# Linear attention, MLP and gated attention in one kernel: earlier loads in the first chunk, another hand-over between the phases, another unit order in the last batch

## The diff under test

In the first chunk, the queries of the second batch are loaded as soon as the first chunk's token sums are done, all eight early weight pieces are loaded ahead of that, and ScalarE splits four pieces where it split two before the MLP. GpSimd takes two of the key subtractions, from a copy of the maxima. Dummy matmuls (`keep_clock`) stand in TensorE's stream before the first MLP. In every chunk, the items from `kmaxT` to `qsub0` come half a step later. Between the phases, the low parts of the first y come before the ninth chunk's results leave, the tail of y comes straight from `ysb`, the first four projections have banks of their own, and the first batch's gates are computed in between its units. In the last batch, the second pair's units run in the order 4 to 8, 0 to 3; the output tiles 2, 3, 4 come ahead of the last sums, and the last split is made in two halves.

```diff
+        LAST_UNITS = [*range(SUBS[1][0], NS), *range(SUBS[1][0])]
+        WEIGH_LAST = {7: [(0, 0, 0), (0, 0, 1)], 12: [(0, 1, 0), (0, 1, 1)], 17: [(1, 1, 0), (1, 1, 1)], 21: [(1, 0, 0), (1, 0, 1)]}
+        OUT_LAST, OUT_AT = [2, 3, 4, 0, 1], {20: [0], 21: [1, 2]}
-        STEPS_LAST = UNITS + 6
+        STEPS_LAST = UNITS + 5
...
         def bank0(i):
-            return (i + 1) % 2
+            return (OB[0], OB[1], TB[:, 0:512], TB[:, 512:1024])[i] if i < 4 else bank((i + 1) % 2)
...
-        HALF = dict(zip(ORDER, (3, 4, 5, 6, 7, 8, 9, 10, 11, 12, 13, 14,
+        HALF = dict(zip(ORDER, (3, 4, 6, 7, 8, 9, 10, 11, 11, 12, 13, 14,
...
-        PIECES_AT = {0: [2, 3], 1: [4, 5], 3: [6, 7], 5: [8, 9], 7: [10, 11], 9: [12, 13], 11: [14, 15]}
+        PIECES_AT = {0: [4, 5], 1: [6, 7], 3: [8, 9], 5: [10, 11], 7: [12, 13], 9: [14, 15]}
...
                     load_v(st)
-                    load_q(st)
                     if not first:
+                        load_q(st)
                         move_tokens(c)
...
-            for n in range(EARLY - 2):
+            for n in range(EARLY):
                 load_piece(n)
             sp_.wait_ge(xn_t, CT)
             load_k((0, 1))
+            need(sp_, "x_mm", (0, 0), NT)
+            load_q((0, 1))
             store_tail((0, 0))
-            for n in range(EARLY - 2, EARLY):
-                load_piece(n)
...
-            sp_.dma_start(y_in[:, :, CW:S], first_y(slice(CW, S))).then_inc(y_tl, 16)
...
+            pool.wait_ge(ktop_a, 1)
+            for t in (3, 4):
+                need(pool, "ksub_v", (0, 0), t)
+                top = ktop[0][0 : ROWS[t], :].rearrange("p (h d) -> p h d", h=H)
+                pool.tensor_tensor(k_tile(t), k_tile(t), top, ALU.subtract).then_inc(sems["ksub_v"], 1)
...
-            split_out((0, 7), 0, 1)
+            split_out((0, 7), 0, 1, SECOND, 1)
+            split_out((0, 7), 0, 1, FIRST, 2)
...
+            act.wait_ge(kmax_h, 1)
+            act.copy(ktop[0][:], hb[1][:]).then_inc(ktop_a, 1)
             for s in ("ksub0", "ksub1", "qsub0", "qsub1"):
                 step(s, START)
-            high_piece(0)
-            high_piece(1)
+            for n in range(4):
+                high_piece(n)
...
                 if st is not None:
                     hidden(st, 0)
+                else:
+
+                    for kt in range(KT):
+                        dve.wait_ge(y0hi_a, kt + 1)
+                        dve.tensor_tensor(Y[0][1][:, kt, 0:CW], y_in[:, kt, 0:CW], plain(Y[0][0][:, kt, 0:CW]), ALU.subtract).then_inc(y0lo_v, 1)
                 y_leaves(c)
...
+                    if first and n < 3:
+                        gates(st, 0, n)
...
-            for part in range(3):
-                gates((0, 0), 0, part)
             batch((0, 0), first=True)
...
+            def keep_clock(n, dst):
+
+                for _ in range(n):
+                    pe.matmul(dst[:, 3 * P : 4 * P], ident[:], ident[:], start=True, stop=True)
+
             pe.wait_ge(const_g, 2)
             pe.wait_ge(const_v, 4)
             START = (0, 0)
+            keep_clock(24, yb[1])
             step("kmaxT", START)
+            keep_clock(6, yb[1])
             step("kbc", START)
+
+            pe.matmul(hb[1][:], ones[:], kmx[0][:], start=True, stop=True).then_inc(kmax_h, 1)
+            keep_clock(10, yb[1])
...
+            keep_clock(12, yb[1])
             need(pe, "kv_v", START, 2)
...
+            need(pe, "x_v", START, 1)
+            keep_clock(40, yb[3])
...
             for i, f in enumerate(ORDER0):
                 what, x = f
-                if i >= 2:
+                if i == 4:
+                    need(pe, "y_v", (PAIRS, 0), KT)
+                if i >= 6:
                     evacuated((0, 0), 0, ORDER0[i - 2])
...
-            for t in range(NT):
-                if t == 0:
-                    need2(pe, "osb_a", (0, 6), 0, NT)
-                if t == 4:
-                    need2(pe, "osb_a", (0, 7), 0, 1)
-                output((0, 7), 0, t, SC[:, t % 4, :])
+            for i in (3, 4):
+                output_last(i)
```

More of the change, by code:

```diff
@@ L285, in weighed, with unit, order_of, out_bank_last @@
         def weighed(n, first, last):
-            own = [(w, 0) for w in WEIGH.get(n, [])] if n < UNITS or last else []
+            if last:
+                own = [(w, 0) for w in WEIGH_LAST.get(n, [])]
+            else:
+                own = [(w, 0) for w in WEIGH.get(n, [])] if n < UNITS else []
             return own + ([] if first else [(w, -1) for w in WEIGH.get(n + UNITS, [])])
-        def unit(n):
-            return n // NS, n % NS
+        def unit(n, turn):
+            return n // NS, LAST_UNITS[n - NS] if turn and n >= NS else n % NS
         def half_of(s):
             return 0 if s < SUBS[0][1] else 1
-        def order_of(w):
-            return 4 * w[0] + 2 * w[1] + w[2]
+        def order_of(w, turn):
+            return 4 * w[0] + 2 * (1 - w[1] if turn and w[0] else w[1]) + w[2]
+        FIRST, SECOND = slice(0, CHUNK[0]), slice(CHUNK[0], S)
+        def out_bank_last(i):
+            return SC[:, (2, 3, 0, 1, 2)[i], :]
         def mine(m):
@@ L607, in batch @@
                     out_stores(st, -1)
-            sp_.wait_ge(y0lo_v, KT + 1)
+            for o in y_out:
+                sp_.wait_ge(o, 16 * (B + 3))
+            sp_.wait_ge(y0lo_v, KT)
             load_y((0, 0), 1)
@@ L616, in _ @@
             batch((0, 7), more=False)
[L617 removed]
+            out_stores((0, 7), 0, OUT_LAST)
             sp_.wait_ge(o_out[0], 16 * (3 * B + 1))
@@ L719, in batch @@
                         u, shift = lagging(n, 2, first, last)
-                        scale(st, shift, u)
-                        scale(st, shift, u + 1)
+                        scale(st, shift, u, last and shift == 0)
+                        scale(st, shift, u + 1, last and shift == 0)
                     if more and 5 <= n < 5 + 2 * KT:
@@ L850, in fill_hi, with output, low_half @@
                     output(st, shift, x, src)
[L852 to L858, removed]
+            def output(st, shift, i, src, order=range(NT)):
+                t = order[i]
+                need2(act, "out_mm", st, shift, i + 1)
+                per = (3, 2)[i % 2] * 16
+                act.wait_ge(o_out[i % 2], st[0] * (2 * per) + ((st[1] + shift) * per + (i // 2 + 1) * 16))
+                act.copy(osb[i % 2][0 : ROWS[t], :], src[0 : ROWS[t], :]).then_inc(sems["osb_a"], 1)
+            def low_half(st, shift, w, turn):
                 p, h, e = w
-                need2(act, "o_mm", st, shift, order_of(w) + 1)
+                need2(act, "o_mm", st, shift, order_of(w, turn) + 1)
                 act.copy(otmp[:, e, 0 : CHUNK[h]], OB[e][HD:P, 0 : CHUNK[h]]).then_inc(sems["otmp_a"], 1)
@@ L867, in split_out, with split_half @@
                 act.copy(OT[0][:, g, 0:S], OF[:, g, :]).then_inc(sems["othi_a"], 1)
+            def split_half(st, cols, sums):
+                need2(act, "osum_v", st, 0, sums)
+                act.copy(OT[0][:, 1, cols], OF[:, 1, cols]).then_inc(sems["othi_a"], 1)
             def gate_exp(st, shift):
@@ L894, in batch @@
                         split_out(st, -1, 1, first)
+                    if n == 0 and first:
+                        gate_exp(st, 0)
                     if n == 11 and not last:
@@ L898, in batch @@
                         split_out(st, 0, 0, first)
+                    if last and n == 19:
+                        split_half(st, SECOND, 6)
             for kt in range(KT):
@@ L916, in _ @@
             batch((0, 7), last=True)
-            split_out((0, 7), 0, 1, False)
-            for t in range(NT):
-                output((0, 7), 0, t, SC[:, t % 4, :])
+            split_half((0, 7), FIRST, 8)
+            for i in range(1, NT):
+                output((0, 7), 0, i, out_bank_last(i), OUT_LAST)
         @block.vector
@@ L1203, in over_sum, with masked @@
                 ins.then_inc(sems["rrec_v"], 1)
-            def masked(st, n, first):
-                s = unit(n)[1]
+            def masked(st, n, first, last):
+                s = unit(n, last)[1]
                 w = keys_of(s)
                 need2(dve, "s_mm", st, 0, n + 1)
-                if lagging(n, NS, first, False):
+                if last and n >= NS:
+                    need2(dve, "p_t", st, 0, s + 1)
+                elif lagging(n, NS, first, False):
                     u, shift = lagging(n, NS, first, False)
@@ L1218, in masked, with add_halves @@
                     m = mask[:, CW - w : CW]
-                dve.tensor_tensor_reduce(to, score_bank(n), m, -1.0, 3.0e38, ALU.add, ALU.min, nmax[:, n : n + 1]).then_inc(sems["nmax_v"], 1)
-            def add_halves(st, shift, w, first):
+                dve.tensor_tensor_reduce(to, score_bank(n, last), m, -1.0, 3.0e38, ALU.add, ALU.min, nmax[:, n : n + 1]).then_inc(sems["nmax_v"], 1)
+            def add_halves(st, shift, w, first, turn):
                 p, h, e = w
```

(59 more changed lines are left out.)

94 lines of the change are left out of this document (48 added, 46 removed).

## The program it belongs to

```python
def _attn_ref(q, k, v):                      # q, k, v: (8, 8, 576, 64)
    q_s = softmax(q, axis=-1)                # exp(q - max) / (sum + 1e-9)
    k_s = softmax(k, axis=2)                 # over the 576 tokens
    kv = np.einsum('bhsd,bhse->bhde', k_s, v)
    return np.einsum('bhsd,bhde->bhse', q_s, kv)

def _moe_ref(x, g_ln, w_ch1, w_ch2):         # x: (8, 576, 512), w: 512x2048, 2048x512
    mu = np.mean(x, axis=-1, keepdims=True)
    var = np.mean((x - mu) ** 2, axis=-1, keepdims=True)
    xn = (x - mu) / np.sqrt(var + 1e-06) * g_ln
    return x + np.maximum(xn @ w_ch1, 0.0) @ w_ch2

def _moe2_ref(x, w_gate, wq, wk, wv, wo):    # 4 experts of width 64, top 2
    logits = x @ w_gate
    topk = ...                               # the two largest of four
    w = softmax over the two chosen logits
    for e in range(4):
        q, k, v = x @ wq[e], x @ wk[e], x @ wv[e]
        a = causal softmax of q @ k.T / 8
        ye = a @ v @ wo[e]
        out += (w of e where e was chosen, else 0) * ye
    return out
```

## Baseline

| What | us |
|---|---|
| Time, median of 3 runs | 1351.04 (1349.72 to 1351.27) |
| The profiled execution | 1352.02, span 1350.0 |
| PE (matmul) busy | 1275.5, 94% |
| DVE busy | 695.5, 52% |
| ACT busy | 462.7, 34% |
| POOL busy | 241.9, 18% |

### Profiler output for the unedited kernel

How to read it: one execution, slowest core, us unless ns; L and a number is a source line. 1 busy time by engine, 2 the same in 40 slices (tenths; PEclk the granted TensorE clock), 3 DMA queues, 4 the chain that set the end, 5 groups by cost and what they waited for, 6 DMA issues and landing times.

```text
span 1350.0 us, 19776 instructions
## 1 busy us (share of the span) xinstructions
PE 1275.5 (94%) x7312; PEld 1073.6 (80%) x7312; DVE 695.5 (52%) x1801; ACT 462.7 (34%) x1031; POOL 241.9 (18%) x264
## 2 busy tenths in 40 slices
PE   3679999999999999999999999996899999999986
PEld 3568888888888888888888888886788898888875
DVE  5636355455454464563553233115667766676652
ACT  3344131121121222212211111212566666666663
POOL 1322100000000000000000000113554544652321
PEclk9889999999999999999999999999799999999997
DMA  8452440531621612702701302303102102200111
GB/s 168 123 112 67 117 83 11 135 59 26 139 40 35 146 23 69 126 9 70 133 4 32 94 15 68 90 0 93 47 19 71 50 23 71 71 17 21 36 36 35
DMA packets 257228, 87.27 MB, mean 65 GB/s; under 512 B 200048, under 2 KB 245104, under 8 KB 257136
## 3 DMA queue, kind: packets, MB, share of 16 engines
q1 hardware_dynamic: 252448, 84.85, 26.9%
q10 hardware_dynamic: 4688, 1.18, 0.6%
HBM read 49.29 MB, written 19.92 MB: 51 GB/s over the span
## 4 chain that ended last, share of the span: by engine, by line
PE 88%; DVE 4%; issue 3%; ACT 1%; DMA 1%; POOL 1%; SPq 1%; ACTq 0%; POOLq 0%; DVEq 0%
PE hb L1284 29%; PE yb L1364 28%; PE sc L1284 15%; PE ob L1501 4%; PE tb L1483 4%; PE pa L1301 3%; PE sc L1470 3%; PE pa L1292 1%; DVE pt_lo L1245 1%; DMA vsb<-in_v_dram 1%; POOL prob L710 1%; ACT pt_hi L887 1%; DMA ksb<-in_k_dram 0%; DMA qx<-in_q_dram 0%; PE pa L1313 0%
## 5 line engine op out<-in xcount | busy, mean ns | idle before, releaser
L1084 DVE SCALAR_TENSOR_TENSOR hid_lo<-hb,hid_hi 128x512 fp32r<-128x512 f32 x144 | 99.6, 691 | 413.4 <-ACT hid_hi L781 413.4
L781 ACT ACTIVATE hid_hi<-hb 128x512 fp32r<-128x512 f32 x144 | 86.0, 598 | 636.7 <-PE hb L1284 636.1
L1364 PE MATMUL yb<-hid_hi,w_hi 128*128 128x512 f32 x576 | 230.2, 400 | 7.3 <-DVE hid_lo L1084 7.3
L1284 PE MATMUL hb<-xn_hi,w_hi 128*128 128x512 f32 x576 | 228.3, 396 | 0.0
L1364 PE MATMUL yb<-hid_hi,w_lo 128*128 128x512 f32 x576 | 225.4, 391 | 0.0
L1364 PE MATMUL yb<-hid_lo,w_hi 128*128 128x512 f32 x576 | 225.1, 391 | 0.0
L1284 PE MATMUL hb<-xn_lo,w_hi 128*128 128x512 f32 x576 | 224.5, 390 | 0.0
L1284 PE MATMUL hb<-xn_hi,w_lo 128*128 128x512 f32 x576 | 224.5, 390 | 0.0
L1364 PEld LDWEIGHTS yb<-hid_hi,w_hi 128*128 128x128 f32 x576 | 108.6, 189 | 31.2 <-DVE hid_lo L1084 7.4
L1284 PEld LDWEIGHTS hb<-xn_hi,w_hi 128*128 128x128 f32 x576 | 108.3, 188 | 25.5 <-issue 2.2
L1364 PEld LDWEIGHTS yb<-hid_lo,w_hi 128*128 128x128 f32 x576 | 108.8, 189 | 23.6 <-issue 1.7
(11 more groups left out here) (181 smaller groups left out, 2168.8 us busy)
## 6 DMA issues: line engine op xcount, KB each, us to landing
qx<-in_q_dram SPq DMA_DIRECT2D x32, 288.0 KB, 5.1
ksb<-in_k_dram SPq DMA_DIRECT2D x8, 1024.0 KB, 5.6
stage<-in_moe_w_ch_dram SPq DMA_DIRECT2D x16, 512.0 KB, 3.8
xn_lo<-ksb SPq DMA_DIRECT2D x128, 64.0 KB, 2.0
y_scratch<-ysb SPq DMA_DIRECT2D x32, 256.0 KB, 3.0
ysb<-xsb SPq DMA_DIRECT2D x128, 64.0 KB, 2.1
out_dram<-osb SPq DMA_DIRECT2D x32, 256.0 KB, 2.0
y_in<-y_scratch SPq DMA_DIRECT2D x28, 288.0 KB, 3.5
```

Source lines behind the costliest of these rows:

```text
L781: act.activation(HID[f % 2][0][:], hb[f % 2][:], ACT.Relu).then_inc(sems["hhi_a"], 1)
L1084: dve.scalar_tensor_tensor(out=lo[:], in0=hb[f % 2][:], scalar=0.0, in1=plain(hi[:]), op0=ALU.max, op1=ALU.subtract).then_inc(sems["hlo_v" ...
L1284: ins = pe.matmul(dst, l, r, start=(n == 0), stop=(n == len(terms) - 1))
L1364: ins = pe.matmul(yb[j][:], l, r, start=(f == 0 and m == 0 and not first), stop=(f == FT - 1 and m == 2), skip_group_check=True)
```

## Timing with the edit

The edit saved 2.3% of the run time.

The changed kernel takes 1320.87 us (median of 4 runs, 1320.64 to 1322.25), against 1351.15 us for the kernel before in the same session. The ratio is 0.977, 95% interval 0.9756 to 0.9783: 30.3 us less. The profiled execution spans 1318.8 us, 31.2 less than before. TensorE is busy for 97% of it instead of 94%. Its busy time went up by 9.2 us although the span fell, because the dummy matmuls (24.3 us) are counted in it.

A forecast was written before the change was run, and what follows sets the result against it. TensorE, busy 94% of the span, was taken to set the time. Savings of 10.3 + 2.1 + 4 + 6 + 5 + 9 = 36 us, less 3 for new waits, gave 1318 us, range 1308 to 1330.

The forecast's parts named there:

- The wait in the first MLP, 10.3 us, by the early queries: First chunk: queries loaded right after the token sums remove TensorE's 7.3 us wait for hid_lo and about 3 us of half clock.
- The shift of the maxima by half a step, 2.1 us: First chunk: moving the maxima's transpose half a step later removes the shorter of two waits behind kmx, 2.1 us.
- The start, 4 us: Before the first MLP: dummy matmuls bring 42 to 48 us near full clock, 2.5 us; with VectorE freed sooner, 4 us together.
- The change of phases, 6 + 5 us: Between phases: the y_lo wait, its half clock and the tail's store and reload go, 6 us; half the nmax wait, 5.
- The end, 5.2 + 4 us: Last batch: only 12 of 30 output matmuls remain behind the last sum, 5.2 us; short units come last, 4 us more.
- the 18 output matmuls counted as gone from behind the last sum: At the end: of 30 output matmuls taking 8.60 us, only 12 remain behind the last sum, saving 5.2 us.
- The term for the shorter last units, 4 us: Last batch: the last units become the short ones, where TensorE was busy 12.38 of 23 us; 4 us saved.
- The 3 us taken off for new waits: Whole kernel: an allowance of 3 us, subtracted from the summed savings, for waits the change might create.
- The way to a slower kernel that the prediction named: Start: 40 half-speed dummies delay the first MLP, gates stall VectorE and GpSimd, early loads delay values; 1356 us, slower chance 0.02.

## Afterwards

### Why the prediction was right, and which of its steps were not

The prediction said 1318 us with a range of 1308 to 1330, and the time was 1320.9 us. The main cause of the outcome: TensorE bounds this kernel, and the change took away or shortened its waits (7.3 us in the first MLP, 7.3 and 3.3 at the change of phases) with the half-clock stretches behind them, and shortened the drain at the end. The largest part was shown by undoing it: with the weight pieces, the next queries and the table of half steps as before, the kernel took 1331.0 us, 10.1 more, and TensorE's wait in the first MLP was back at 6.9 us. In the trace the gain of 31.2 us divides into 10.8 us in the first MLP, 1.4 in the transposes ahead of it, 11.7 at the change of phases, 1.2 in the later chunks and 6.8 in the rest up to the end, less 0.7 us lost before the transposes.

- **The wait in the first MLP, 10.3 us, by the early queries.** The size was about right and the cause was wrong. With the queries put back to their old place alone the kernel took 1320.6 us, as fast as changed; with the weight pieces put back alone it took 1318.3 us; with both, 1325.9; with both and the table of half steps, 1331.0. The wait needed two of the old arrangements at once: weights split late, which held up the values and whatever stood behind them in the queue, and queries behind the values. The early slot for the queries' maxima then made it longer. The prediction took the part that it saw in the diff for the one that acts and did not ask what else let the transfer start sooner. That the size still came out was luck: the wait vanished, but not by the step that was to remove it.
- **The shift of the maxima by half a step, 2.1 us.** Put back alone the kernel took 1323.0 us, 2.1 us more, with the wait of 2.1 us for the maxima in its trace. That the number fits is luck: the changed kernel has a new wait of 1.5 us for the normalized key sums, so the first MLP gained only 0.6 us by the shift, and another 1.2 came in the later chunks (754.4 us with the old table, 753.2 with the new), of which the prediction had nothing. With the early queries and weights undone as well the shift is worth 5.2 us, by runs that scatter over 6.8 us. The first two terms were 12.4 us together; undone together they cost 10.1.
- **The start, 4 us.** Too high. The dummies did hold the clock (0.53 became 1.00 in 42 to 48 us, and the 24 matmuls from the transposes on took 3.06 us instead of 5.38), but 0.83 us of that went into a new wait in front of the first MLP. Removing all of them cost 2.1 us. In the changed kernel's trace the first MLP began only 0.7 us sooner than before (47.21 against 47.91), since the values landed late and the key sums began at 21.38 us instead of 19.87. This looks like scatter and not like the change: in six other traces with the same start the key sums began anywhere from 19.7 to 21.6 us, and the first MLP at 45.25 to 46.36, which is 1.6 to 2.7 us sooner than in the one trace of the kernel before. The dummies at the very start do not hold the clock reliably either: it was 0.57 in 20 to 28 us of the profiled execution, just when the 80 key sums ran. GpSimd's two subtractions were not undone by themselves; without the dummies and with these subtractions the first MLP began at 47.89 us, as before.
- **The change of phases, 6 + 5 us.** Right in sum: 11.7 us in the trace. Put back alone, the gates cost 3.7 us and the order of the low parts 3.9 us. The remaining 4 us were not undone by themselves: banks of their own for the first projections, and the tail of y taken from the chip instead of out and back. That these make the rest is not shown.
- **The end, 5.2 + 4 us.** Too high by 2 us: with the whole end as before the kernel took 7.2 us more. The term that failed is the 18 output matmuls counted as gone from behind the last sum: moving the three tiles back cost 3.1 us, not 5.2. Only six of them come ahead of the last weighted sum, and they delay it by 2.90 us, at half clock; the other 12 still come behind it. What they save is TensorE's wait for the split of the last sum, which they fill: 3.3 us before, 2.2 with the outputs late. The term for the shorter last units, 4 us, came to 4.1.
- **The 3 us taken off for new waits.** Near the truth: the new waits of 1.5 us in the first MLP and 0.83 us in front of it are 2.3 us. The prediction named neither.

The undone parts, each measured against the changed kernel, add up to 10.1 (three things in the first MLP) + 2.1 (dummies) + 3.7 + 3.9 + 7.2 = 27.0 us of the 30.3. Each has an error of some 2 us, and parts undone singly need not add up, as the first MLP shows; so no large cause seems to be missing, and the rest of 3 us is not settled.

The way to a slower kernel that the prediction named, dummies that outlast VectorE's statistics, did not come about: after them TensorE still waited 0.4 us for the normalized tokens.

### What to carry to other kernels

When an engine waits for a late transfer, write down every condition under which that transfer could be issued sooner or asked for later; here either of two changes alone removed the wait, so that undoing them one at a time would have called both useless. Price a wait of TensorE together with the half-clock stretch behind it, and fill those waits that cannot be removed with idle matmuls, into a free bank, no longer than the wait: near the end of this kernel 20 of them, together with separate output buffers, brought most of another 4.9 us. Work moved ahead of the last result gains only the idle time that it fills: here 18 matmuls, 5.2 us of work, gained 3.1 us, of which 2.2 are the wait that they filled. And when a term comes out at its forecast size, look whether its wait is gone and no new one stands in its place: here 2.1 us were one wait traded for a shorter one, and a gain elsewhere.

### What the runs showed of the hardware that was not expected

The same instructions at the start of the kernel landed on either side of a clock change from one profiled execution to the next. The 80 key-sum matmuls, of a median 315 ns in the changed kernel (4.80 us for all, at a granted clock of 0.57 in 20 to 28 us), had one of 222 ns with the queries put back, an edit that acts only tens of us later, and took 2.7 us for all (1.00 in the same window). So a single trace does not settle 2 us in this place. The starts of the first transposes differed by up to 2.3 us (40.99 to 43.31) among kernels whose code up to there is nearly the same.
